# The second ffn's 512-column products laid as two of 256 columns

### What does this kernel compute?

```python
# x: attention output, (2304, 512)
h = x @ w_in                                   # first ffn, d_ff = 2048
x = (np.maximum(h, 0.0) + alpha * np.minimum(h, 0.0)) @ w_out
h = x @ w2_in                                  # second ffn, d_ff = 2048
g = np.where(h > 0.0, h, np.exp(np.minimum(h, 0.0)) - 1.0)
out = (g @ w2_out).astype(np.float32)
```

### What was edited?

The unit products call a new helper in place of `three`. It issues each matmul as two over half of the moving columns, with the same weights named in both. The first matmul of a bank, which carries the start flag, stays whole. Everything else of the kernel is as before.

```diff
--- before.py
+++ after.py
@@ -269,6 +269,19 @@
             pe.matmul(psum, l_lo, r_hi, start=start, stop=False)
             pe.matmul(psum, l_hi, r_lo, start=False, stop=False)
             return pe.matmul(psum, l_hi, r_hi, start=False, stop=stop)
+
+        def three_in_halves(pe, psum, left, right, start, stop):
+
+            (l_hi, l_lo), (r_hi, r_lo) = left, right
+            wide = psum.shape[1]
+            halves = [slice(0, wide // 2), slice(wide // 2, wide)]
+            for cols in [slice(0, wide)] if start else halves:
+                pe.matmul(psum[:, cols], l_lo, r_hi[:, cols], start=start, stop=False)
+            for cols in halves:
+                pe.matmul(psum[:, cols], l_hi, r_lo[:, cols], start=False, stop=False)
+            for cols in halves:
+                last = pe.matmul(psum[:, cols], l_hi, r_hi[:, cols], start=False, stop=stop and cols == halves[-1])
+            return last
 
         def x_tile(t, kk):
             return xT[:, t * TG:(t + 1) * TG, kk, :]
@@ -984,8 +997,9 @@
                     elif bank < KC:
                         pe.wait_ge(y_copied, (TILES - 1) * KC + bank + 1)
                 b, toks = n % NG, slice(s * P, (s + 1) * P)
-                last = three(pe, ps[:, bank, 0:DM], (common[:, b, 0, toks], common[:, b, 1, toks]),
-                             (w_hi[:, 1, chunk, :], w_out_lo[:, chunk, :]), j == 0 and i < 2, j == HC - 1 and i >= 2)
+                last = three_in_halves(pe, ps[:, bank, 0:DM], (common[:, b, 0, toks], common[:, b, 1, toks]),
+                                       (w_hi[:, 1, chunk, :], w_out_lo[:, chunk, :]), j == 0 and i < 2,
+                                       j == HC - 1 and i >= 2)
                 if s == TS - 1:
                     last.then_inc(u2_done, 1)
                 elif j == HC - 1 and i >= 2:
```

### What did one profiled run look like?

How to read it: one execution, slowest core, us unless ns; L and a number is a source line. 1 busy time by engine, 2 the same in 40 slices (tenths; PEclk the granted TensorE clock), 3 DMA queues, 4 the chain that set the end, 5 groups by cost and what they waited for, 6 DMA issues and landing times.

```text
span 903.3 us, 17048 instructions
## 1 busy us (share of the span) xinstructions
PE 895.9 (99%) x6555; PEld 831.9 (92%) x6555; DVE 536.3 (59%) x1033; ACT 301.3 (33%) x693; POOL 281.4 (31%) x402
## 2 busy tenths in 40 slices
PE   9999999999999999999999999999999999999998
PEld 7898989999999999999999998888898888889887
DVE  6776567555665354464465576566755657665563
ACT  5643334322422131231322233233432325332233
POOL 5999962222222054463575441100011100000000
PEclk9999999999999999999999999999999999999999
DMA  9985422122210035354272244444454443634411
GB/s 187 202 186 149 127 61 62 48 51 55 69 30 15 16 118 163 105 164 152 82 245 71 74 147 118 118 110 123 148 152 120 117 118 110 194 109 119 121 38 70
DMA packets 117807, 100.80 MB, mean 112 GB/s; under 512 B 63952, under 2 KB 80352, under 8 KB 117728
## 3 DMA queue, kind: packets, MB, share of 16 engines
q1 hardware_dynamic: 116512, 99.41, 39.8%
q10 hardware_dynamic: 1216, 0.30, 0.2%
HBM read 80.29 MB, written 19.40 MB: 110 GB/s over the span
## 4 chain that ended last, share of the span: by engine, by line
PE 73%; DVE 1%; ACT 0%; issue 0%; DVEq 0%
PE ps L269 24%; PE ps L271 24%; PE ps L270 24%; PE ps L581 0%; DVE common L328 0%; PE ps L569 0%; PE ps L557 0%; PE ps L541 0%; PE ps L528 0%; PE ps L549 0%; PE ps L517 0%; DVE xT L737 0%; PE ps L537 0%; ACT xT L1061 0%; DVE stats L719 0%; DVE stats L707 0%
## 5 line engine op out<-in xcount | busy, mean ns | idle before, releaser
L271 PE MATMUL ps<-common,w_hi 128*128 128x384 f32 x768 | 258.2, 336 | 0.0
L270 PE MATMUL ps<-common,w_hi 128*128 128x384 f32 x768 | 258.1, 336 | 0.0
L270 PEld LDWEIGHTS ps<-common,w_hi 128*128 128x128 f32 x768 | 144.6, 188 | 0.0
L271 PEld LDWEIGHTS ps<-common,w_hi 128*128 128x128 f32 x768 | 144.3, 188 | 0.0
L269 PE MATMUL ps<-common,w_out_lo 128*128 128x384 f32 x384 | 133.3, 347 | 0.4 <-DVE common L350 0.4
L269 PE MATMUL ps<-common,w_in_lo 128*128 128x384 f32 x384 | 132.8, 346 | 0.4 <-DVE common L328 0.2
L346 ACT ACTIVATE common<-act_g 128x384 fp32r<-128x384 f32 x96 | 50.5, 526 | 210.5 <-PE ps L271 127.3
L1028 ACT ACTIVATE act_g<-act_g 128x384 f32<-128x384 f32 x96 | 50.5, 526 | 195.1 <-DVE act_g L1024 195.1
L269 PE MATMUL ps<-w_hi,common 128*128 128x512 f32 x288 | 113.6, 394 | 0.0
L271 PE MATMUL ps<-w_hi,common 128*128 128x512 f32 x288 | 113.5, 394 | 0.0
L270 PE MATMUL ps<-w_out_lo,common 128*128 128x512 f32 x288 | 113.5, 394 | 0.0
(11 more groups left out here) (116 smaller groups left out, 1417.4 us busy)
## 6 DMA issues: line engine op xcount, KB each, us to landing
ring<-w_in_parts SPq DMA_DIRECT2D x168, 256.0 KB, 2.6
w_in_parts<-parts SPq DMA_DIRECT2D x8, 1280.0 KB, 5.7
out<-xT SPq DMA_DIRECT2D x18, 256.0 KB, 2.2
xT<-in_moe_w_in SPq DMA_DIRECT2D x16, 256.0 KB, 4.7
xT<-in_moe_w_out SPq DMA_DIRECT2D x16, 256.0 KB, 4.4
raw<-in_moe_w_in SPq DMA_DIRECT2D x16, 256.0 KB, 6.3
w_in_parts<-parts SPq DMA_DIRECT2D x8, 512.0 KB, 3.2
w_stage<-in_moe_w_out SPq DMA_DIRECT2D x16, 256.0 KB, 2.6
```

What stands on the lines that cost most here:

```text
L270: pe.matmul(psum, l_hi, r_lo, start=False, stop=False)
L271: return pe.matmul(psum, l_hi, r_hi, start=False, stop=stop)
```

### How long did it take before?

| What | Value |
|---|---|
| Time, median of three | 906.2 us |
| Profiled execution, time / span | 905.44 us / 903.3 us |
| PE busy | 895.9 us (99%) |
| PEld (weight loads) busy | 831.9 us (92%) |
| DVE / ACT / POOL busy | 536.3 / 301.3 / 281.4 us |
| PE matmuls, weight loads | 6555, 6555 |
| Granted TensorE clock | full in all 40 slices |
| Share of the chain that ended last | PE 73%, DVE 1% |

### What was predicted before the run?

TensorE was taken to bound the changed stage. Streaming time was to stay the same, while 1692 halves at a likeliest 122 ns instead of 117 added 8 us, giving 914 us, between 905 and 934.

### What happened to the run time?

The edit saved 0.74% of the run time.

The changed kernel takes 898.5 us in the median of four runs (897.7 to 900.5) against 906.05 us for the kernel before on the same chip: ratio 0.9926, 95% interval 0.9913 to 0.9939. It is 0.74% faster.

What follows compares the result with a forecast made beforehand.

Steps and rivals of the forecast that it cites:

- TensorE bounds the second ffn: Changed stage, 528 to 901 us: TensorE busy 372.2 of 373 us, so stream changes reach the end almost whole.
- 0.46 ns a column with hardly a fixed part: Matmul price in the changed stage, read from starts 233 ns apart at 512 columns and 177 ns at 384.
- two halves cost what the whole did. Nothing is taken away: Unit products: a half of 256 columns streams in 117 ns, so cutting saves no streaming time.
- loads would be made again for the second half: Unit products: 846 more weight loads, starts 110 ns apart, which would just fit in about 117 ns.
- The extra 5 ns a half for a "switch": Unit products: a small switch cost makes a half likeliest 122 ns instead of 117; +8 us over 1692 halves.
- The way to a faster kernel: Changed stage: second load costs no slot, shorter stream smooths TensorE's gaps; at most 0.8 us, 905.4 us; chance of faster 0.04.
- The forecast's direction: Whole kernel: slower, chance 0.68, by +8 us at the likeliest price.
- The forecast's 117 ns: Unit products: streaming time expected for a half of 256 columns, from 0.46 ns a column.

Runs made afterwards that it cites:

- the map: Matmuls on constants alone, weights and moving columns each begun at eight offsets behind a multiple of 512 bytes; 226.6 to 234.9 ns at 512 columns.

### Why was the prediction wrong?

The forecast was 914 us, 8 us slower, and the kernel became 7.5 us faster. The main cause is that fp32r products of this kernel do not cost a fixed time a column: a product of 512 columns took 233.4 ns and two halves of 256 took 227.2 ns, and with halves in the stream the untouched 384-column products beside them fell from 176.6 to 173.0 ns. 846 times 6.2 ns and 1008 times 3.6 ns are 8.8 us; the second ffn became 8.4 us shorter.

- That TensorE bounds the second ffn, and that a change of its stream goes into the end whole, was right: its stage went from 385.6 to 377.2 us and the kernel by 7.5 us.
- "0.46 ns a column with hardly a fixed part", and from it "two halves cost what the whole did. Nothing is taken away", was the step that failed. It was read off one pair of widths, 233 and 177 ns, and carried over to 256 columns as 117 ns; the halves took 113.6 ns. In cycles of 2.4 GHz at the full granted clock the prices are 560 for 512 columns, 424 for 384 and 272 for 256: 48, 40 and 16 over the columns. The added parts of 512 and 384 columns happen to grow with the width, which looks like an even price a column. The first ffn's products of 384 columns, at 173.3 ns in the same profile, contradicted it and were not looked at.
- That loads would be made again for the second half, and need 107 to 110 ns, was right: a cut into 384 and 128 columns took 283 ns a pair and 948.5 us. The extra 5 ns a half for a "switch", taken from bf16 products of 80 columns, did not exist in this stream; that term was sized 1692 times 5 ns, 8 us, and the halves came out 3 ns below 117 instead. It rested on a misreading, as two rows of the kernel before show:

```profile
1.19 4.05 PE L1236 MATMUL ps<-xT 128*128 128x80 bf16 x58 [1.19 <-DVE xT L1414]
...
6.88 1.25 PE L1236 MATMUL ps<-xT 128*128 128x512 bf16 x5
```

The last of the four products takes the median 268 ns and not the shortest duration, 248 ns, so all 58 start 66 ns apart and not 74. That is 0.83 ns a column, one column a cycle at 1.2 GHz, where the products of 512 columns from 6.88 us on start 216 ns apart, 0.42 ns a column. The opening products thus ran at the lower of TensorE's two clock levels, although the profile prints 1.00 for that stretch. They show no cost of a switch, only a slower clock.
- The way to a faster kernel was priced at 0.8 us, TensorE's idle time. The prices of the products themselves were held fixed, and those of neighbours too. That is where the gain came from.
- That these prices depend on where the tiles lie was shown by moving them. With the weights of the second ffn 64 bytes off a multiple of 512 bytes and the moving columns on one, as the kernel happens to have them behind a 64-byte table, a stream of halves on constants settled at 113.4 ns and whole products at 233.3 ns. With both on multiples of 512 bytes it was 120.0 and 226.7 ns. TensorE's order alone, all other engines at rest, gave the kernels' values on the kernel's tiles. With 448 bytes of padding and nothing else changed, the kernel with halves took 908.9 us, 0.43% slower than the original, and with 128 bytes 907.2 us, 0.16% slower; whole products with the same padding took 905.0 and 901.7 us. The forecast's direction would have held at these two offsets; it had no term for the offset.
- The offset is not the whole of it, and the gain was in part luck. With TensorE's order alone on the kernel's tiles the halves first took 117.5 ns and the block products 176.7 ns, for the first 48 halves, some 11 us, before both fell to 113.4 and 173.0 ns with nothing changed; 144 halves in a row there stayed at 117.8 ns. In the first of these patterns a pair costs 235 ns, more than a whole product's 233.4, and the neighbours gain nothing: by an estimate from these rows the change would then have cost some 2 us. When halves stood in only one unit product of twelve, that was what happened: 117.7 ns a half, 176.5 ns beside them, 905.4 us, no gain. The forecast's 117 ns was the price of this pattern. In the changed kernel the stream fell into the cheaper one at about 540 us and kept it.
- The order of the halves within a unit product, and with it the share of repeated weights and the region of the PSUM bank, made no difference in the kernel (896.5 us, 113.6 ns a half). Repeated weights, accumulation, the data and work of other engines made none in streams with both operands on multiples of 512 bytes. At 64 bytes TensorE's order alone, on constants, overwriting its banks and with every other engine at rest, gave the kernels' values too; repeated weights alone were not tried there.
- Open: how the weight load and the moving stream meet inside the chip so that their offsets count. Only the prices for offsets, widths and mixtures were measured, not the mechanism. Open too is what moves a stream from one pattern to the other, and why products of 384 columns take 176.7 ns on the kernel's tiles, even with no other width among them, where the stream on constants at the same 64 bytes took 174.4 ns.

### What carries over to other kernels?

Where a stream of fp32r matmuls with a load each fills the time, measure the distance between starts for each width, on the tiles where the kernel has them; a few ns times a thousand products decide changes of this size, and two widths do not give a line. Before cutting products, compare the offsets of weights and moving columns from a multiple of 512 bytes: a small table allocated ahead of the big tiles decided the sign of this change. Look at a long stretch of starts and not at one step, since a stream can keep one price for many products and then change to another. After any change of the allocation, judge such a cut anew, and count the other stages that share the tiles.

### What did the runs show of the hardware that was not expected?

- The distance between fp32r products depends on the offset of weights and moving columns on each other, and already a shift of 16 bytes counts: 226.6 to 234.9 ns at 512 columns, 113.3 to 120.7 ns at 256. A shift of the moving columns by 256 bytes changed it by less than 1 ns; the same shift of the weights changed halves by 4.5 ns in two places of the map (117.8 to 113.4 ns). Steps of 16 KB, with both operands on multiples of 512 bytes, changed nothing.
- A stream behind a change of width needs up to a dozen products to settle, so mixtures have prices of their own: 231.5 ns for 512 columns in turn with 384, against 226.7 ns in a row.
- bf16 products of the same width took 216, 162.5 and 109 ns at 512, 384 and 256 columns, 6 cycles over the columns; fp32r took 16 to 52 cycles over them (113.3 ns at 256 columns, 234.9 ns at 512).
- One stream on the same tiles, in the same order, can hold two prices: with TensorE at work alone 48 halves of 256 columns took 117.5 ns each and the products of 384 columns between them 176.7 ns, and from then on it was 113.4 and 173.0 ns. 144 halves in a row on these tiles never left 117.8 ns.
